# Attention tile: state products directly behind the scores, outputs' transposes and router scores ahead of the key-value products

## What was changed

In each attention tile TensorE now does the products with the state right behind the scores, then the next keys' transposes, then the transposes of the previous outputs and their router scores, and only then the key-value products (with the ranks and the flag, where a tile has them). ScalarE copies the transposed outputs (`keep_x`) before it computes a unit's shrinkage or decay exponent. No instruction is added, removed or resized.

```diff
--- before.py
+++ after.py
@@ -632,12 +632,12 @@
                     decay_log(w + 2)
                 if i + 1 < NT and keyed(i + 1):
                     key_rows(i + 1)
+                if i >= 1:
+                    keep_x(i - 1)
                 if odd and w + 2 < NU:
                     shrinkage(w + 2)
                 elif not odd and w + 3 < NU:
                     decay_exp(w + 3)
-                if i >= 1:
-                    keep_x(i - 1)
                 for q in FIRST_AT.get(i, ()):
                     route_log(q, q)
                 for q in RANKS_AT.get(i, ()):
@@ -963,10 +963,13 @@
 
             def attention(i):
                 scores(i)
+                if i % CHUNKS:
+                    from_state(i)
                 if i + 1 < NT and keyed(i + 1):
                     transpose_keys(i + 1)
-                if i % CHUNKS:
-                    from_state(i)
+                if i >= 1:
+                    transpose_y(i - 1)
+                    gates(i - 1)
                 if keyed(i):
                     done = key_values(i)
                     for q in RANKS_AT.get(i, ()):
@@ -976,9 +979,6 @@
                         done = mm(pKV[:, R_FLAG:R_FLAG + 1], cst[:, C_ONES:C_ONES + P], beyond[:, :],
                                   start=True, stop=True)
                     done.then_inc(kv_ps, 1)
-                if i >= 1:
-                    transpose_y(i - 1)
-                    gates(i - 1)
                 within(i)
 
             def ranks(q, n, ps=pKV):
```

## The program it belongs to

```python
# attention: batch 4, 8 heads, 768 tokens, head 48
for t in range(S):
    state = f[:, :, t, :, None] * state + np.einsum('bhd,bhe->bhde', k[:, :, t], v[:, :, t])
    y[:, :, t] = np.einsum('bhd,bhde->bhe', q[:, :, t], state)
# experts: x is y as (3072, 384)
noisy_logits = x @ w_gate + np.log1p(np.exp(x @ w_noise)) * noise
...      # the best two of 8, relu(x @ w1[e]) @ w2[e], mixed by softmax of the two
# dense
h = x @ w_in
out = (h - np.tanh(h)) @ w_out
```

## The kernel as it stood

| what | before |
|---|---|
| median, lowest, highest of 3 | 1036.76, 1035.16, 1039.05 us |
| profiled execution: its time, span | 1035.3 us, 1033.6 us |
| PE busy, PEld busy (share of the span) | 1002.6 us (97%), 893.1 us (86%) |
| DVE, ACT, POOL busy | 439.9, 335.3, 276.6 us |
| the chain that ended last, by engine | PE 90%, DVE 6%, issue 2%, ACT 1% |
| 40 to 60 us: PE, DVE busy; granted clock | 20.00, 17.43 us; 1.00 |
| 60 to 80 us | 19.16, 19.31 us; 1.00 |
| 80 to 100 us | 18.38, 17.92 us; 0.91 |
| 100 to 120 us | 17.51, 19.04 us; 0.91 |
| 120 to 140 us | 19.09, 18.38 us; 1.00 |
| 140 to 160 us | 16.43, 15.56 us; 0.74 |

### Its profile

The page is one execution under the profiler, slowest core; times in us unless marked ns, Lnnn a source line. Parts: engine busy times, 40 slices in busy tenths (PEclk is TensorE's granted clock), DMA queues, the critical chain, the costliest instruction groups (busy, mean ns, idle before and its releaser), DMA issues.

```text
span 1033.6 us, 15278 instructions
## 1 busy us (share of the span) xinstructions
PE 1002.6 (97%) x6390; PEld 893.1 (86%) x6390; DVE 439.9 (43%) x905; ACT 335.3 (32%) x618; POOL 276.6 (27%) x162
## 2 busy tenths in 40 slices
PE   4999989899999999999999999999999999999998
PEld 4887778799999999999999998888888888888887
DVE  6899985222222232222323226534434344344332
ACT  6676542221222222221222224433333333333322
POOL 1004654816070613416070632301102011010000
PEclk8999989999999999999999999999999999999999
DMA  9998535424132331414142232201101011010000
GB/s 352 403 415 317 201 121 207 151 102 165 51 118 104 111 111 50 150 45 150 50 139 84 85 121 82 62 1 62 31 31 46 16 48 45 1 62 1 30 1 31
DMA packets 33482, 112.48 MB, mean 109 GB/s; under 512 B 4352, under 2 KB 17792, under 8 KB 28672
## 3 DMA queue, kind: packets, MB, share of 16 engines
q0 software_dynamic: 10032, 60.56, 16.6%
q1 hardware_dynamic: 23376, 50.88, 13.9%
HBM read 76.82 MB, written 34.60 MB: 108 GB/s over the span
## 4 chain that ended last, share of the span: by engine, by line
PE 90%; DVE 6%; issue 2%; ACT 1%; DMA 0%; SPq 0%; DVEq 0%; ACTq 0%
PE bank L1020 22%; PE bank L1045 19%; PE bank L1070 19%; PE bank L1082 19%; PE bank L1002 2%; PE bank L906 2%; PE bank L960 1%; DVE am L1257 1%; PE bank L1041 1%; PE bank L1040 1%; PE bank L915 1%; PE bank L893 1%; PE bank L935 1%; PE bank L944 1%; DVE ft L1213 1%
## 5 line engine op out<-in xcount | busy, mean ns | idle before, releaser
L1445 DVE SCALAR_TENSOR_TENSOR g_lo<-bank,g_hi 128x384 fp32r<-128x384 f32 x128 | 71.3, 557 | 326.2 <-ACT g_hi L693 326.1
L1045 PE MATMUL bank<-slots,g_hi 128*128 128x384 f32 x768 | 196.3, 336 | 0.0
L1082 PE MATMUL bank<-g_hi,slots 128*128 128x512 f32 x576 | 192.8, 389 | 0.0
L693 ACT ACTIVATE g_hi<-bank 128x384 fp32r<-128x384 f32 (+1 forms) x128 | 66.4, 519 | 362.2 <-PE bank L1041 189.9
L1020 PE MATMUL bank<-dx_hi,slots 128*128 128x448 f32 (+1 forms) x768 | 173.2, 361 | 2.3 <-DVE dx_lo L1437 1.2
L1070 PE MATMUL bank<-dx_hi,slots 128*128 128x512 f32 x576 | 148.5, 393 | 0.6 <-DVE dx_lo L1626 0.6
L1020 PEld LDWEIGHTS bank<-dx_hi,slots 128*128 128x128 f32 x768 | 137.6, 190 | 9.0 <-DVE dx_lo L1437 1.4
L1045 PEld LDWEIGHTS bank<-slots,g_hi 128*128 128x128 f32 x768 | 139.5, 188 | 2.6 <-DVE d_out L1609 0.2
L1045 PE MATMUL bank<-slots,g_lo 128*128 128x384 f32 x384 | 128.9, 336 | 0.0
L1082 PEld LDWEIGHTS bank<-g_hi,slots 128*128 128x128 f32 x576 | 108.1, 188 | 22.5
L1070 PEld LDWEIGHTS bank<-dx_hi,slots 128*128 128x128 f32 x576 | 106.5, 188 | 22.1 <-issue 0.9
(11 more groups left out here) (140 smaller groups left out, 1110.3 us busy)
## 6 DMA issues: line engine op xcount, KB each, us to landing
raw_w<-w_all POOLq DMA_DIRECT2D x20, 1536.0 KB, 6.7
qk<-qk_t SPq DMA_DIRECT2D x11, 1024.0 KB, 9.4
expert_rows<-raw_w POOLq DMA_DIRECT2D x6, 1536.0 KB, 10.5
xg<-expert_rows SPq DMA_DIRECT2D x16, 576.0 KB, 4.2
expert_outs<-d_out SPq DMA_DIRECT2D x48, 192.0 KB, 2.0
vt<-v_pad SPq DMA_DIRECT2D x12, 512.0 KB, 10.2
ft<-f_t SPq DMA_DIRECT2D x11, 512.0 KB, 7.7
out<-d_out SPq DMA_DIRECT2D x18, 256.0 KB, 2.2
```

Source lines behind the costliest of these rows:

```text
L693: nc.scalar.activation(g_hi[:, s % 2, 0:n], pDH[s % 2][:, 0:n], ACT.Relu).then_inc(m_hhi, 1)
L1045: done = mm(pD[j][:, 0:D], g_part[:, s % 2, first:first + P], w_part, start=c == 0 and q == 0, stop=c == FK - 1 and q == 2)
L1082: done = mm(pD[j][:, :], slots[:, at:at + P], g_part[:, s % 2, :], start=c == 0 and n == 0, stop=c == FC - 1 and n == 2)
L1445: done = vec.scalar_tensor_tensor(g_lo[:, s % 2, 0:whole], pDH[s % 2][:, 0:whole], 0.0, g_hi[:, s % 2, 0:whole].bitcast(F32), ALU.max, ALU ...
```

## Expected

TensorE was taken to set the pace up to tile 6, VectorE in most of tiles 7 to 15, both alternating from about 115 us; 1.7 + 0.9 + 1.9 less 0.9 and 1.1 is 2.5 us gained: 1034.3 us, range 1030 to 1038.

## Timing with the edit

New time over old: 1.0055, so slower.

The changed kernel takes 1042.3 us (median of 6, 1039.6 to 1044.17) against 1036.49 us: ratio 1.0055, 95% interval [1.0042, 1.0068]. It is 5.8 us slower. The profiled execution took 1039.92 us, its span is 1038.2 us (before 1035.3 and 1033.6).

The account below looks back on a forecast made before the run.

Parts of the forecast that it names:

- the forecast 2.5 us: Whole attention: gains of 1.7, 0.9 and 1.9 us less losses of 0.9 and 1.1 us.
- Fewer changes of weight tile shape, 0.17 us each: TensorE, attention tiles: two changes fewer in most tiles, one in the others; some 1.7 us gained over tiles 1 to 6.
- Key-value products later cost 0.9 us at 89.8 us and 1.1 us in tile 7: VectorE's new state waits for later key-value products at 89.82 us and in tile 7: losses of 0.9 and 1.1 us.
- Three tiles behind 115 us give 0.9 us: Where TensorE and VectorE alternate, fewer weight tile shape changes on TensorE gain 0.9 us in three tiles.
- Transposes and router scores ahead of the ranks give 1.9 us in tile 22: Tile 22: transposes and router scores, 0.96 and 0.97 us, fill the ranks' wait for VectorE's picks; 1.9 us gained.
- "The experts follow the attention, so it reaches the end.": End of the attention: the 2.5 us gained there carries through to the whole kernel's time, 1034.3 us.
- The way to the other side: VectorE waits about 1 us in each of eight or so routing tiles, TensorE's clock falls: 1043 us; slower given 0.09.

## Review

### Why the prediction was wrong

Forecast were 1034.3 us, range 1030 to 1038; the time is 1042.3 us.

**The main cause.** TensorE does not set when the attention ends: VectorE's chain does, through its masks of the last tile and the routing that brings expert 0's rows. The change makes TensorE faster in tiles where it has slack, and hands VectorE the key-value products later in tiles where VectorE sets the pace. In the traces of the whole change VectorE waited 5.2 and 7.5 us for key-value products, in five tiles, against 0.8 us in two before; its waits for scores fell from 5.9 to 1.0 and 1.1 us. So its masks of the last tile begin 135.53 and 138.16 us behind those of tile 0, against 135.34 us before, and none of the forecast 2.5 us is gained there. With the state products moved alone, and the key-value products and ScalarE's copy back in their old places, the waits were 0.6 us, the masks came after 134.55 us, and the loss fell from 0.55% [0.42, 0.68] to 0.22% [0.03, 0.40]: about 3.4 of 5.7 us hang on that half of the change.

**The second part, TensorE idle and then slow.** TensorE reached the scores of tile 23 2 us earlier and then stood 4.36 us for expert 0's rows, and the granted clock was 0.63 to 0.69 from 155 to 170 us. From the masks of tile 23 to the first product with an expert's second weights it took 18.72 and 18.78 us, 3.1 us more than before (15.63 us); of the 4.6 and 6.5 us by which the two traces are longer this is the largest piece. With unused matmuls in the pause the clock was 1.00 from 155 us on and the same stretch took 16.08 us; the time went from a ratio of 1.0055 to 1.0033, with intervals that overlap a little. The two parts overlap as well: the stretch is 17.49 us with the state products alone.

Point by point:

- *Fewer changes of weight tile shape, 0.17 us each.* Right in mechanism and nearly in size: a full tile takes 5.09 instead of 5.39 us, 0.15 us for each of two changes. Counted from the masks of tile 0, those of tile 7 begin 1.4 us earlier. It was overlooked that the four tiles with ranks save no change: the ranks, 128*128, now stand between two groups of 128*64.
- *Key-value products later cost 0.9 us at 89.8 us and 1.1 us in tile 7.* Right in tile 7: of the 1.4 us only 0.3 us are left at tile 8. At 89.8 us (tile 13) the wait grew from 0.41 to 0.96 us, 0.55 us where I took 0.9. Tile 20 was put at nothing, though its wait stood in the trace of before just like that of tile 13, 0.41 us; it became 1.45 us and cost VectorE's chain 0.7 us. The scatters of expert 0's last rows hang directly on it and began at 136.09 instead of 135.23 us; most of this difference is a later start of tile 0, and counted from there it is 0.2 us. A gain was missed as well: VectorE no longer waits for the scores of tile 13, 0.8 us. Of the other two waits, that of tile 1 took 1.04 us in one trace and 2.93 us in another.
- *Three tiles behind 115 us give 0.9 us.* They gave nothing: from the masks of tile 17 to those of tile 20 it took 15.92 us before and 15.93 us after.
- *Transposes and router scores ahead of the ranks give 1.9 us in tile 22.* TensorE did gain it, and lost it in the pause that follows.
- *"The experts follow the attention, so it reaches the end."* This step failed: it took TensorE's arrival for what the experts wait for. TensorE came to the scores of tile 23 2 us earlier and began to transpose expert 0's rows 1.4 us later, at 155.40 instead of 154.03 us. Before, it began without a visible wait, behind products that ran at half clock, about half a us after the rows had landed (the last part of their load, issued at 149.52 us, took 4.0 us). The chain of waits therefore showed TensorE, and that its slack was so small there was chance. The load of those rows, issued from 149.09 us on before and from 149.96 us after, was the thing to follow. Of that difference, too, 0.7 us are the later start of tile 0, and its last part took 4.9 us after; no run explains these two.
- *The way to the other side*, VectorE waiting about 1 us in eight or so routing tiles and 1043 us, was close in the time, and in part in the cause: the waits came in five tiles, two of them ahead of the routing, and the clock fell behind the pause. The chance given to a slower kernel, 0.09, was far too small.

**What stays open.** With the old order in the five waiting tiles and unused matmuls in the pause the kernel is still 0.17% [0.02, 0.33] slower. In its trace the time from the masks of tile 0 to those of tile 2 is 16.11 us instead of 11.71 us, with TensorE at half clock behind a wait for the first state in tile 1. Other traces have 11.5 to 13.8 us there, so this varies between executions, and one profile per kernel doesn't say how often. Nor did the single remedies add up: the old order in tile 20 alone gave 1.0021, with unused matmuls in the pause too 1.0026, though the stretch behind the masks of tile 23 went from 18.22 to 14.90 us. Why tile 20 alone gave so much is not shown: in its trace VectorE came to the masks of tile 23 later, 136.55 us behind those of tile 0.

### What to carry to other kernels

Where two engines take turns at setting the pace, order one engine's work by what the other waits for next; a saving on the engine with slack is spent in its next wait. Before counting a gain on TensorE, follow each input of the next stage (here the rows through routing, scatter and load) to the engine that makes it last. A busy TensorE at half clock in front of a stage can hide a wait that appears once it gets faster.

### What the runs showed of the hardware that was not expected

- Five matmuls of 512 columns whose results nobody reads made the kernel faster, 1.0033 [1.0018, 1.0049] against 1.0055 [1.0042, 1.0068], though they held TensorE for 4.6 us: the granted clock was 1.00 from 155 to 170 us, and 0.63 to 0.69 without them. In the kernel with the old order in five tiles they brought 1.0017 against 1.0033.
- The same products take nearly twice as long at the lower level: scores 2.08 and 1.16 us, state products 1.97 and 1.09 us. So a wait of VectorE for such products is not a fixed price: 1.04 us in one execution of the same program, 2.93 us in another, where the state products took 1.97 us. The granted clock reads 1.00 in that second trace, so the durations say here what the clock rows don't.
